# Attention and two MLPs in float32 on one Trainium2 core: the second MLP's weight operands are made once, beside the first MLP, and stored

### What does this kernel compute?

```python
for c in range(nc):                       # attention in chunks of 32, 16 left, 8 right, 8 memory keys
    scores = scale * np.matmul(q_c, k_full.transpose(0, 1, 3, 2))
    a = softmax(scores)
    out[:, :, c_start:c_end] = np.matmul(a, v_full)
x = out as (3072 tokens, 512)
h = x @ w_in                              # first MLP: 512 -> 2048 -> 512
x = (s * maximum(h, 0)**2 + b) @ w_out
g, val = x @ w_gate, x @ w_val            # second MLP: 512 -> 1536 -> 512
out = (g / (1 + exp(-g)) * val) @ w_out2
```

### What does the change do?

The weight operands of the second MLP are no longer made in its steps. Each of the 6 x 3 weight blocks of 256 hidden columns is cut into two units, 36 in all (`UNITS`). Beside blocks 1 to 4 of the first phase, nine units each in portions of 1, 3, 3 and 2 (`UNIT_QUOTA`), SyncE loads a unit into the free slots of `stage`, GpSimd makes the four sums, casts the high parts and subtracts the low parts (`make_unit`) into `y_sb`, which is free between the store of one block's y and the copies of the next, and SyncE stores both to memory (`store_unit`, scratch tensors `w_in_scratch` and `w_out_scratch`). ScalarE waits for a block's stores before it writes `y_sb`.

In the second phase GpSimd issues the loads of finished operands: per step two of 128x3584 floats (`load_parts`) and one of 128x2048 (`load_out_weights`). The sums of x are made in one go (`x_sums`), in the second step of the pass before, into buffers of their own. The low parts of x5, x4 and x3 move from VectorE to GpSimd (`late_x_low`, in two halves each) and have a semaphore of their own. ScalarE's high parts of x4 and x3 for a next pass move behind the first copy of its first step. VectorE's `m_low(n, 2)` moves ahead of `C12`. `stage` has four slots in place of three.

```diff
-STAGES = 3
+STAGES = 4
+UNITS = [(p, what, i) for p in range(NF2 // 2) for what in range(3) for i in range(2)]
+UNIT_QUOTA = [1, 3, 3, 2]
+UNITS_OF_BLOCK = sum(UNIT_QUOTA)
...
+w2_in = nc.dram_tensor("w2_in_scratch", [NP2, 2, P, 2, 2, PARTS], F32R, kind="Internal").ap()
+w2_out = nc.dram_tensor("w2_out_scratch", [NP2, P, 2, 2, D], F32R, kind="Internal").ap()
...
+unit_raw = [stage[:, 2 * i:2 * i + 2, :].rearrange("p a c -> p (a c)") for i in range(2)]
+unit_hi, unit_lo = y_sb[:, 0:PARTS], y_sb[:, PARTS:2 * PARTS]
...
+def wait_x_parts(engine, j, q):
+    if q in ORDER[:4]:
+        engine.wait_ge(xp_ready, 4 * j + ORDER.index(q) + 1)
+    else:
+        engine.wait_ge(late_xp_ready, 3 * j + ORDER.index(q) - 3)
...
-    def load_stage2(n, which):
-        if n:
-            if which < 2:
-                sp.wait_ge(wp_ready[which], 2 * n)
-            else:
-                sp.wait_ge(wo_ready, n)
-        sp.dma_start(stage2[:, which, :], w2[n % NP2, which]).then_inc(stage2_in[which], 16)
+    def load_unit(u):
+        if u >= 2:
+            sp.wait_ge(unit_lo_ready, u - 1)
+        else:
+            sp.wait_ge(w_ready, N1)
+        sp.dma_start(unit_raw[u % 2][:, 0:PIECE], w2[u]).then_inc(unit_in[u % 2], 16)
+    def store_unit(u):
+        p, what, i = UNITS[u]
+        columns = PARTS if what < 2 else D
+        hi, lo = [w2_in[p, what, :, i, part, :] if what < 2 else w2_out[p, :, part, i, :] for part in range(2)]
+        sp.wait_ge(unit_hi_ready, u + 1)
+        sp.dma_start(hi.bitcast(F32), unit_hi[:, 0:columns]).then_inc(unit_hi_stored, 16)
+        sp.wait_ge(unit_lo_ready, u + 1)
+        sp.dma_start(lo.bitcast(F32), unit_lo[:, 0:columns]).then_inc(unit_lo_stored, 16)
+    def pass_units(first, n):
+        for u in range(first, first + n):
+            if u + 1 < len(UNITS):
+                load_unit(u + 1)
+            store_unit(u)
...
+    load_qk(2 * NPAIR)
+    load_v(2 * NPAIR)
+    load_unit(0)
+    unit = 0
+    for n in range(2 * NPAIR + 1, NB * NPAIR + 1):
+        if n < NB * NPAIR:
+            load_qk(n)
+        pass_units(unit, UNIT_QUOTA[(n - 1) % NPAIR])
+        unit += UNIT_QUOTA[(n - 1) % NPAIR]
+        if n < NB * NPAIR:
+            load_v(n)
...
-    def weight_sums(n, half):
-        pool.wait_ge(stage2_in[half], 16 * (n + 1))
...
-    def weight_lows(n, half):
-        pool.wait_ge(wp_hi_ready[half], 2 * n + 1)
...
+    def make_unit(u):
+        what = UNITS[u][1]
+        pool.wait_ge(unit_in[u % 2], 16 * (u // 2 + 1))
+        sums = 4 * sum(w < 2 for _, w, _ in UNITS[:u])
+        if what < 2:
+            nc.gpsimd.tensor_tensor(unit_part(u, 4), unit_part(u, 0), unit_part(u, 3),
+                                    ALU.add).then_inc(unit_summed, 1)
+            nc.gpsimd.tensor_tensor(unit_part(u, 6), unit_part(u, 1), unit_part(u, 0),
+                                    ALU.subtract).then_inc(unit_summed, 1)
+            pool.wait_ge(unit_summed, sums + 1)
+            nc.gpsimd.tensor_tensor(unit_part(u, 5), unit_part(u, 4), unit_part(u, 1),
+                                    ALU.subtract).then_inc(unit_summed, 1)
+            pool.wait_ge(unit_summed, sums + 3)
+            nc.gpsimd.tensor_tensor(unit_part(u, 7), unit_part(u, 2), unit_part(u, 5),
+                                    ALU.subtract).then_inc(unit_summed, 1)
+            pool.wait_ge(unit_summed, sums + 4)
+            parts, columns = unit_part(u, 1, 7), PARTS
+        else:
+            parts, columns = unit_part(u, 0, 4), D
+        if u % UNITS_OF_BLOCK == 0:
+            pool.wait_ge(stored, 16 * (u // UNITS_OF_BLOCK + 2))
+        else:
+            pool.wait_ge(unit_hi_stored, 16 * u)
+            pool.wait_ge(unit_lo_ready, u)
+        nc.gpsimd.tensor_copy(unit_hi[:, 0:columns].bitcast(F32R), parts).then_inc(unit_hi_ready, 1)
+        pool.wait_ge(unit_hi_ready, u + 1)
+        if u % UNITS_OF_BLOCK:
+            pool.wait_ge(unit_lo_stored, 16 * u)
+        nc.gpsimd.tensor_tensor(unit_lo[:, 0:columns].bitcast(F32R), parts, unit_hi[:, 0:columns],
+                                ALU.subtract).then_inc(unit_lo_ready, 1)
+    def load_parts(n, half):
+        if n:
+            pool.wait_ge(in_ready, in_count(n - 1, half, ORDER[-1]))
+        pool.dma_start(wp[half][:, :, :, :], w2_in[n % NP2, half]).then_inc(wp_in[half], 16)
+    def load_out_weights(n):
+        if n >= 2:
+            pool.wait_ge(out_ready, NY * (n - 1))
+        pool.dma_start(wo[:, n % 2, :, :, :], w2_out[n % NP2]).then_inc(wo_in, 16)
...
-    def early_x_sums(j):
+    def x_sums(j):
         pool.wait_ge(x_in_sem, 32 * (j + 1))
+        if j:
+            for q in (ORDER[3], ORDER[-1]):
+                wait_x_parts(pool, j - 1, q)
         x_part_sum(x_part[7], x_part[3], x_part[7], ALU.subtract)
         pool.wait_ge(xt_ready, 4 * j + 1)
         x_part_sum(x_part[6], x_part[7], x_part[1], ALU.add)
-    def late_x_sums(j):
         pool.wait_ge(xt_ready, 4 * j + 2)
-        pool.wait_ge(xp_ready, part_count(j, 1))
         x_part_sum(x_part[5], x_part[3], x_part[6], ALU.subtract)
-        pool.wait_ge(xp_ready, part_count(j, 2))
         x_part_sum(x_part[4], x_part[2], x_part[6], ALU.subtract)
-    weight_sums(0, 0)
-    weight_lows(0, 0)
-    early_x_sums(0)
-    late_x_sums(0)
+    def late_x_low(j, q):
+        pool.wait_ge(xp_hi_ready, high_count(j, q))
+        for k in range(2):
+            last = nc.gpsimd.tensor_tensor(xp_lo[q][:, k, :], x_part[q][:, k, :],
+                                           xp_hi[q][:, k, :].bitcast(F32), ALU.subtract)
+        last.then_inc(late_xp_ready, 1)
+    for u in range(len(UNITS)):
+        make_unit(u)
+    pool.wait_ge(unit_hi_stored, 16 * len(UNITS))
+    pool.wait_ge(unit_lo_stored, 16 * len(UNITS))
+    pool.wait_ge(g_used, NF1 * (NB - 1) + 4)
+    load_parts(0, 0)
+    load_parts(0, 1)
+    x_sums(0)
+    pool.wait_ge(g_used, NF1 * (NB - 1) + 14)
+    load_out_weights(0)
+    for q in ORDER[4:]:
+        late_x_low(0, q)
     for n in range(NSTEP):
         j, step = n // NP2, n % NP2
-        weight_sums(n, 1)
-        weight_lows(n, 1)
-        if n + 1 < NSTEP:
-            weight_sums(n + 1, 0)
+        if n:
+            load_parts(n, 1)
+            if step == 0:
+                late_x_low(j, ORDER[5])
+                late_x_low(j, ORDER[6])
         gate_product(n, 1, 1, 3)
         gate_product(n, 2, 2, 2)
         gate_product(n, 3, 0, 1)
+        if n:
+            load_out_weights(n)
         if n + 1 < NSTEP:
-            weight_lows(n + 1, 0)
-        out_weight_low(n)
-        if step == NP2 - 2 and j + 1 < PASSES:
-            early_x_sums(j + 1)
+            load_parts(n + 1, 0)
+        if step == 1 and j + 1 < PASSES:
+            x_sums(j + 1)
         if step == NP2 - 1 and j + 1 < PASSES:
-            late_x_sums(j + 1)
+            late_x_low(j + 1, ORDER[4])
...
-        pe.wait_ge(wp_ready[half], 2 * n + (1 if W_PART[q] < 3 else 2))
+        pe.wait_ge(wp_in[half], 16 * (n + 1))
         if step == 0 and half == 0:
-            pe.wait_ge(xp_ready, part_count(j, q))
+            wait_x_parts(pe, j, q)
...
-    def weight_highs(n, half):
-        act.wait_ge(stage2_in[half], 16 * (n + 1))
...
+        units = min(UNITS_OF_BLOCK * t, len(UNITS))
+        if units:
+            act.wait_ge(unit_hi_stored, 16 * units)
+            act.wait_ge(unit_lo_stored, 16 * units)
...
-        weight_highs(n, 1)
         act.wait_ge(in_ready, in_count(n, 0, 1))
         if n:
             act.wait_ge(t_ready, 3 * n)
         nc.scalar.copy(c_of[0][:, 0, :], in_ps[0][0]).then_inc(p1_taken, 1)
+        if j and step == 0:
+            x_high(j, 4)
+            x_high(j, 3)
...
-            for q in ORDER[2:]:
+            for q in ORDER[2:4]:
```

150 lines of the change are left out of this document (44 added, 106 removed).

### What does the profiler show before the change?

The page is one execution under the profiler, slowest core; times in us unless marked ns, Lnnn a source line. Parts: engine busy times, 40 slices in busy tenths (PEclk is TensorE's granted clock), DMA queues, the critical chain, the costliest instruction groups (busy, mean ns, idle before and its releaser), DMA issues.

```text
span 1199.9 us, 16612 instructions
## 1 busy us (share of the span) xinstructions
PE 1164.5 (97%) x6432; PEld 947.5 (79%) x6432; DVE 673.9 (56%) x884; ACT 485.2 (40%) x759; POOL 480.2 (40%) x340
## 2 busy tenths in 40 slices
PE   8899999999999999999988999998999997999998
PEld 6688888888888888888876888776888876888887
DVE  4554433353344343342355777777777778777775
ACT  5554543444443354344354333333333343333331
POOL 3554000000000000010248777868777786777761
PEclk8999999999999999999999999998999998999999
DMA  8443211111121121120201311112231111311101
GB/s 244 132 121 103 71 49 37 70 59 36 46 73 58 36 71 43 42 79 10 88 26 62 124 54 52 52 53 79 89 129 52 54 41 53 103 53 53 53 18 71
DMA packets 28588, 82.26 MB, mean 69 GB/s; under 512 B 3296, under 2 KB 3680, under 8 KB 27744
## 3 DMA queue, kind: packets, MB, share of 16 engines
q1 hardware_dynamic: 27360, 74.66, 19.5%
q10 hardware_dynamic: 1152, 6.55, 1.4%
HBM read 68.62 MB, written 12.58 MB: 68 GB/s over the span
## 4 chain that ended last, share of the span: by engine, by line
PE 87%; issue 4%; POOL 3%; DVE 2%; ACT 2%; DMA 1%; DVEq 0%; ACTq 0%; POOLq 0%
PE ps L585 9%; PE ps L587 8%; PE ps L588 8%; PE ps L539 7%; PE ps L514 7%; PE ps L516 7%; PE ps L515 7%; PE ps L540 7%; PE ps L541 7%; PE ps L604 5%; PE ps L605 5%; PE ps L606 5%; PE ps L507 2%; PE ps L482 2%; PE ps L495 2%
## 5 line engine op out<-in xcount | busy, mean ns | idle before, releaser
L403 POOL TENSOR_TENSOR s_part<-stage 128x256 f32<-128x256 f32 x36 | 40.0, 1110 | 421.6 <-DMA stage<-w 418.9
L943 DVE TENSOR_SCALAR hid<-hid,sb_col 128x512 f32<-128x512 f32 x96 | 56.4, 587 | 196.8 <-ACT hid L756 196.7
L998 DVE TENSOR_TENSOR c_half<-ps,c_half 128x512 f32<-128x512 f32 x180 | 123.7, 687 | 73.1 <-PE ps L588 42.2
L539 PE MATMUL ps<-hid_hi,w_hi 128*128 128x512 f32 x384 | 154.4, 402 | 1.9 <-DVE hid_lo L951 1.9
L514 PE MATMUL ps<-x_hi,w_hi 128*128 128x512 f32 x384 | 152.4, 397 | 0.0
L540 PE MATMUL ps<-hid_lo,w_hi 128*128 128x512 f32 x384 | 150.6, 392 | 0.0
L541 PE MATMUL ps<-hid_hi,w_lo 128*128 128x512 f32 x384 | 150.2, 391 | 0.0
L516 PE MATMUL ps<-x_hi,w_lo 128*128 128x512 f32 x384 | 149.8, 390 | 0.0
L515 PE MATMUL ps<-x_lo,w_hi 128*128 128x512 f32 x384 | 149.5, 389 | 0.0
L754 ACT ACTIVATE hid<-ps 128x512 f32<-128x512 f32 x96 | 57.2, 596 | 197.2 <-PE ps L516 197.2
L604 PE MATMUL ps<-wo_hi,m_hi 128*128 128x512 f32 x288 | 113.9, 396 | 9.2 <-DVE m_lo L1019 9.2
(11 more groups left out here) (102 smaller groups left out, 2229.4 us busy)
## 6 DMA issues: line engine op xcount, KB each, us to landing
stage<-w SPq DMA_DIRECT2D x54, 512.0 KB, 3.6
stage<-w SPq DMA_DIRECT2D x32, 256.0 KB, 2.7
k_sb<-k_t SPq DMA_DIRECT2D x20, 384.0 KB, 3.3
v_sb<-v_t SPq DMA_DIRECT2D x20, 384.0 KB, 3.5
x_scratch<-y_sb ACTq DMA_DIRECT2D x6, 1024.0 KB, 3.9
x_in<-x_scratch SPq DMA_DIRECT2D x6, 1024.0 KB, 7.0
out<-acc SPq DMA_DIRECT2D x24, 256.0 KB, 2.0
q_sb<-q_t SPq DMA_DIRECT2D x20, 256.0 KB, 2.7
```

The source lines that it names most:

```text
L539: nc.tensor.matmul(y_ps[d], hi, hid_hi[:, f % 4, :], start=(f == 0), stop=False)
```

### How long did it take before?

| | |
|---|---|
| three runs | 1203.4 us median, 1201.54 to 1204.31 |
| the profiled execution | 1201.89 us, its span 1199.9 us, granted TensorE clock 0.989 |
| busy | PE 97%, PEld 79%, DVE 56%, ACT 40%, POOL 40% |
| first phase, second phase | 0 to 623.5 us, 623.5 us to the end |
| VectorE, usual length of 128x512 | L998 0.69, L951 and L1019 undisturbed 0.69, L943 0.59 us |
| x parts, 128x1024 | L726 on ScalarE 1.05 us, L915 on VectorE undisturbed 1.21 us, L434 on GpSimd 2.4 to 2.7 us |
| y to memory | 1 MB, 3.9 us from issue to landing |

### What did the forecast say?

TensorE's waits and the lower clock around them, mostly in the second MLP, were taken as the bound. Terms: -34.5 + 3.5 + 6 - 3 = -28 us, so 1173.9 profiled and a median of 1175, range 1166 to 1208.

### What happened to the run time?

Change in run time: -1.7%.

The changed kernel takes 1181.8 us (median of 4 runs, 1180.4 to 1183.4) where the kernel before, timed beside it, takes 1202.5: a ratio of 0.983, 95% interval 0.9806 to 0.9855. The forecast was 1175 in a range of 1166 to 1208: the sign and the range hold, the point is 7 us too low. The profiled execution took 1181.36 us, span 1179.5.

The account below looks back on a forecast made before the run.

Parts of the forecast that it names:

- What bounds the kernel: Whole kernel: TensorE is busy 1164.5 of 1199.9 us, so time is won only where it waits or runs slow.
- the three places named: Second MLP: its first step and the step changes into passes 1 and 2, with 34.5 us lost, 22.6 of it idle.
- Part 1: Second MLP: weight preparation leaves its steps and x work moves; gain up to 34.5 us, bounds 22.6 and 34.5.
- part 2: Second MLP: loading finished weights costs 3.5 us, between 0 and 12; the gate half's load has 4.0 us to spare.
- Rival 1: Second MLP: loads from GpSimd's queue are slow and every step waits; 49 us at half rate, 1224; chance 17.
- Rival 3: Second MLP: VectorE holds up GpSimd's load issues, 2.5 us each, 1 us late in 17 steps; 1192; chance 10.
- Part 3: First MLP: GpSimd's units beside it cost 1.5 us at each of four block heads, 6 us, between 0 and 16.
- the slack of 1.3 us: Block heads, first MLP: the first pair's L899 ends at 246.18, the transposes start at 247.52.
- Rival 2: Block heads: each of four vector instructions waits a full 2.1 us subtraction, 35 us in four heads; 1204; chance 13.
- Part 4: Kernel start: a fourth stage buffer lets a load start a piece earlier; -3 us, between -3.1 and 0.
- The chances: Whole kernel: faster 77 in 100, same 4, slower 19; the forecast itself, 1166 to 1187, has 60.
- What would show it: Signs: no TensorE wait over 1 us after 645, 29.9 us steps, 1 to 3 us head waits, none of 2.1 at 49.

Follow-up runs that it names:

- the second execution: The changed kernel run once more, unedited, beside the edited kernels: 1180.8 us, ratio 0.9828 to the kernel before.

### Why was the prediction right or wrong?

- **What bounds the kernel**: right. TensorE's waits and the clock behind them were all there was to win, and they were at the three places named.
- **Part 1 (-34.5) with part 2 (+3.5), -31.0 together**: measured 28.6 and 28.9, so 2 us too much. The loss in steps 0 and 1 is 3.4 us (0.6 to 0.7 of waiting on the load as forecast, 1.4 not forecast), the pass changes lose 2.4 where 2 had been charged. What was missed is a collision: the prediction moved x5, x4 and x3 to GpSimd, "which is free", and did not ask whom GpSimd would hold up. In step 0 it was VectorE's L960, a wait of 1.44 us. The mechanism was right but not divided: the argument listed the preparation and the moved x work and put one price on both, and the runs give GpSimd's and ScalarE's preparation about half of the gain at the pass changes (12.1 of 21.2 us).
- **The load from GpSimd**: an issue costs 0.59 and 0.54 us (taken: 1), the rate is 442 GB/s (414), wo's issue and the gate half's landing lie 0.6 + 8.9 = 9.5 us apart (9.4 reckoned from the gate product's end), about 4 us ahead of need. The Trainium skill's rule ("DMA: Bandwidth & Descriptors", section "Anatomy of one DMA") makes an estimate of 8.6 us of it, 0.9 too short. Rival 1, the slow queue, has no sign in the trace.
- **Rival 3, issue held up by VectorE**: no issue of GpSimd in the steady steps took longer than 0.59 us. Not seen in this kernel, whose VectorE mostly reads PSUM there.
- **Part 3 (+6)**: this step failed. Measured 13.4 and 11.5 in two executions of the changed kernel, and 9.8 to 11.8 in five runs that leave the heads as they are. The place, the instructions and the slack of 1.3 us were right. What was mis-sized: one subtraction and one cast were set against the chain, 1.5 us a head; in blocks 1 and 3 the second unit follows at once, so that two subtractions of 2.1 us fall on two VectorE instructions, 1.9 us each. With what else is held up the chain grows by 4.6 us, and less the 1.3 of slack these heads cost 3.3 us each; in half of them the wait also brings a lower clock, 4.9 in all. In blocks 2 and 4, where the second unit is an output weight's and its subtraction takes 1.4 us, a head waits 0.8 to 1.1 us and costs 1.5 to 1.8 in all, the size that had been forecast. Rival 2 had the right kind of price and the wrong count: it let all four instructions wait.
- **Part 4 (-3)**: right, 3.0 between the two marks; over the executions with three buffers 1.9 to 4.8, beyond the stated -3.1 in one of them.
- **The cast of 896 columns** was taken as 1.5 us and takes 0.93 to 1.20.
- **Sum**: -28.6 + 13.4 - 3.0 = -18.2 us in the profiled execution; the two differ by 20.5, the rest is an earlier start (32.26 us for block 1's first scores, 34.46 before), which the second execution (34.18) does not repeat. In this execution the second MLP gained 2.4 us less than forecast and the heads cost 7.4 more; that the point came within 7 us owes 2.2 us to luck, the earlier start, which no term foresaw.
- **The chances**: with a line at 2%, 0.983 counts as the same, to which the prediction gave 4 in 100. It booked its whole own range up to 1187 as faster, although a gain of 2% ends near 1179. The gain itself, 1.7%, is clear of the noise.
- **What would show it**: no wait over 1 us after 645 and the waits in the heads came out; steps through the pass changes are 30.8 and 31.2 us instead of 29.9; at 49 us the 2.1 us wait is 0.8.

### What carries over to other kernels?

Work that is moved to an idle engine must be priced by whom it holds up, not by whether its engine has time: here GpSimd was idle and its 36 units still cost up to 13 us, which one wait behind the critical chain of each block gave back whole. When a chain has little slack, count every instruction of it that can meet the new work, including the unit that comes second, and allow for what the clock may take behind each longer wait. And if an edit does two things (removes work and reorders what stays), take them apart before crediting one of them.

### What did the runs show of the hardware?

- These operations of VectorE stood while GpSimd worked: 2.91 us for 128x768 elements (0.96 alone), 1.73 for 128x8 (0.17 alone), and 9.04 for 128x1024 beside six of GpSimd in a row (1.2 alone). A reduction, L929, kept its 0.95 us beside GpSimd's sums. A subtraction of 128x512 kept its 0.68 us while a store moved at 408 GB/s.
- The same wait can cost two prices. Behind 2.8 us of waits the clock averaged 0.72 over 6 us in seven of 14 heads and stayed at 1.00 in the other seven; the block was 4.9 or 3.3 us longer. In the heads of blocks 2 and 4, with at most 1.3 us of waits, the clock stayed at 1.00 in all 14.
- The same bytes in the same 14 KB rows land 7.4 us after issue from SyncE's queue and 8.9 from GpSimd's (7.7 when nothing is ahead of them), no difference that a plain step notices. The rule that a float32r target needs GpSimd ("DMA: Bandwidth & Descriptors", section "SWDGE vs HWDGE vs iDMA", in the Trainium skill) is one of types, not of data: named float32 on both sides, the load goes out from SyncE and the matmuls read the same operands.
